# Lower bound loaded first, input and weight steps of layer one moved between units, the last unit by halves, two products swapped

**Profile.** The page is one execution under the profiler, slowest core; times in us unless marked ns, Lnnn a source line. Parts: engine busy times, 40 slices in busy tenths (PEclk is TensorE's granted clock), DMA queues, the critical chain, the costliest instruction groups (busy, mean ns, idle before and its releaser), DMA issues.

```text
span 996.0 us, 11869 instructions
## 1 busy us (share of the span) xinstructions
PE 987.8 (99%) x4390; PEld 822.4 (83%) x4390; DVE 750.8 (75%) x778; ACT 734.0 (74%) x1015; POOL 171.5 (17%) x180
## 2 busy tenths in 40 slices
PE   8999999999999999999999999999999999999998
PEld 7988888888888888888888888888888888888886
DVE  5877678578677766845668798888888878878786
ACT  6876867767767767676777787787787778678764
POOL 3413144233233310001101101201110110110000
PEclk9999999999999999999999999999999999999999
DMA  8533333324344140053430011110200201100112
GB/s 201 124 70 74 85 95 97 113 67 117 121 112 101 71 115 1 1 206 130 166 120 14 1 43 22 21 43 4 40 11 34 43 0 40 31 13 1 22 22 40
DMA packets 158568, 65.45 MB, mean 66 GB/s; under 512 B 138860, under 2 KB 148014, under 8 KB 158510
## 3 DMA queue, kind: packets, MB, share of 16 engines
q1 hardware_dynamic: 152734, 48.27, 20.2%
q0 software_dynamic: 3616, 15.73, 4.1%
q10 hardware_dynamic: 2160, 0.70, 0.3%
HBM read 40.70 MB, written 23.99 MB: 65 GB/s over the span
## 4 chain that ended last, share of the span: by engine, by line
PE 98%; DVE 1%; DMA 0%; ACT 0%; issue 0%; POOL 0%; POOLq 0%; DVEq 0%
PE S L1189 51%; PE U L1176 42%; PE U L1141 4%; DMA extra<-in_lower_bound_dram 0%; PE S L1229 0%; PE U L1107 0%; DVE H L932 0%; PE S L1099 0%; DVE G L937 0%; DVE V L804 0%; ACT extra L619 0%; ACT extra L624 0%; DVE keep L1092 0%; ACT extra L547 0%; DVE keep L959 0%
## 5 line engine op out<-in xcount | busy, mean ns | idle before, releaser
L1189 PE MATMUL S<-G,W_down 128*128 128x512 f32 (+2 forms) x2280 | 560.2, 387 | 0.0
L1189 PEld LDWEIGHTS S<-G,W_down 128*128 128x128 f32 x2280 | 427.9, 188 | 85.4
L1176 PE MATMUL U<-VF,W_up 128*128 128x512 f32 (+1 forms) x1848 | 459.9, 388 | 0.1
L1176 PEld LDWEIGHTS U<-VF,W_up 128*128 128x128 f32 x1848 | 346.4, 188 | 71.6 <-DVE H L919 0.9
L602 ACT ACTIVATE keep<-U 128x512 f32<-128x512 f32 (+1 forms) x352 | 208.9, 594 | 215.6 <-PE U L1176 215.5
L937 DVE TENSOR_TENSOR G<-H,G 128x1024 fp32r<-128x1024 f32 (+3 forms) x208 | 238.4, 1147 | 97.1 <-ACT G L651 96.6
L651 ACT ACTIVATE G<-H 128x1024 fp32r<-128x1024 f32 (+3 forms) x208 | 200.4, 986 | 4.5 <-DVE H L932 2.0
L932 DVE SCALAR_TENSOR_TENSOR H<-H,extra 128x1024 f32<-128x1024 f32 (+1 forms) x96 | 116.4, 1213 | 45.2 <-ACT extra L629 40.1
L919 DVE TENSOR_TENSOR H<-U,keep 128x1024 f32<-128x1024 f32 (+1 forms) x88 | 107.2, 1219 | 49.5 <-ACT keep L602 48.8
L911 DVE TENSOR_TENSOR H<-U,keep 128x1024 f32<-128x1024 f32 (+1 forms) x88 | 106.8, 1213 | 36.3 <-PE U L1176 35.9
L613 ACT ACTIVATE H<-H 128x1024 f32<-128x1024 f32 x80 | 84.4, 1055 | 0.0
(11 more groups left out here) (91 smaller groups left out, 398.4 us busy)
## 6 DMA issues: line engine op xcount, KB each, us to landing
ready_up<-G POOLq DMA_DIRECT2D x8, 896.0 KB, 3.9
W_up<-ready_up SPq DMA_DIRECT2D x8, 896.0 KB, 6.4
extra<-in_f_logit_dram SPq DMA_DIRECT2D x44, 128.0 KB, 3.2
extra<-in_x_dram SPq DMA_DIRECT2D x44, 128.0 KB, 3.2
middle<-sent SPq DMA_DIRECT2D x22, 256.0 KB, 3.4
V<-middle SPq DMA_DIRECT2D x5, 1024.0 KB, 4.9
out_dram<-extra SPq DMA_DIRECT2D x40, 128.0 KB, 2.7
ready_down<-G POOLq DMA_DIRECT2D x8, 512.0 KB, 2.9
```

What stands on the lines that cost most here:

```text
L1176: mm = nc.tensor.matmul(U[:, bank, 0:w], w_form(j, wp, a), v_form(stage, vp, b), start=fresh and i == 0, stop=i == 2, skip_group_check=True)
L1189: return nc.tensor.matmul(S[:, 2 * d + h, 0:w], W_down[:, j, wp, at], g_of(u, e, gp)[:, h * w:(h + 1) * w], start=j == 0 and e == 0 and k ...
```

**Timings so far.**

| part | before |
|---|---|
| median of three runs | 996.93 us |
| the profiled execution, its own time | 997.88 us |
| its span in the profile | 996.0 us |
| TensorE matmul busy | 987.8 us (99%) |
| TensorE busy from 0 to 16.5 us | 12.72 us |
| TensorE busy from 16.5 to 980 us | all but 0.06 us |
| TensorE busy from 980 to 996 us | 11.67 us |
| VectorE, ScalarE, GpSimd busy | 750.8, 734.0, 171.5 us |
| ScalarE's leaky step of layer one (L613), mean of one | 1055 ns |
| chain that ended last | TensorE 98% |

**Reference program.**

```python
sig = 1.0 / (1.0 + np.exp(-f_logit))
f = lower_bound[None, None, :] + (1.0 - lower_bound[None, None, :]) * sig
for t in range(S):
    h = f[:, t] * h + (1.0 - f[:, t]) * x[:, t]
    y[:, t] = h
h = y.reshape(6080, 256) @ w_in
y = np.maximum(0.01 * h, h) @ w_out
h = y @ w2_in
g = np.where(h >= 1, h, np.where(h <= -1, 0.0, (h + 1) ** 2 / 4))
out = g @ w2_out
```

**Patch.** The load of the lower bound goes from GpSimd's queue to the head of SyncE's. GpSimd's three steps for each of the eight weight pairs start at units 3, 8, 11, 16, 19, 24, 27 and 32 (counted from the first Strassen unit) in place of every third unit. In layer one ScalarE makes the high parts of the two double-buffered blocks at the ends of units 3 and 4 of a stage, not 4 and 5, VectorE the low parts in units 4 and 5, not 5 and 6, and the first half of each scan is written at the end of the unit before. The very last unit is added, bent and multiplied by column halves. In the first Strassen unit the second and third product change places.

```diff
-W2_FIRST, W2_STEP = 3, 3
+W2_UNITS = (3, 8, 11, 16, 19, 24, 27, 32)
@@ SyncE
+            sp.dma_start(rows[:, :], lower_bound.rearrange("(k p) -> k p", p=P)).then_inc(s_rows, 16)
             load_first(sp, f_logit, stage_f, 0, slice(0, 2), s_f0[0])
@@ GpSimd
-            pool.dma_start(rows[:, :], lower_bound.rearrange("(k p) -> k p", p=P)).then_inc(s_rows, 16)
...
             def pace(pair, step):
-                pool.wait_ge(s_product, len(PRODUCTS) * (W2_FIRST + W2_STEP * pair + step))
+                pool.wait_ge(s_product, len(PRODUCTS) * (W2_UNITS[pair] + step))
@@ ScalarE, layer one, end of a unit
-                if j in (4, 5):
-                    (double_high if ahead < STAGES1 else double2_high)(ahead, j - 4)
+                if ahead < STAGES1 and j in (3, 4):
+                    double_high(ahead, j - 3)
+                if ahead == STAGES1 and j in (4, 5):
+                    double2_high(ahead, j - 4)
@@ VectorE, layer one, one unit
-                if inputs and j == 3:
-                    scan(ahead, 0)
+                if inputs and j in (3, 6):
+                    scan_half(ahead, j // 3 - 1, 1)
+                    scan_carry(ahead, j // 3 - 1)
                 if inputs and j == 4:
                     sum_early(ahead)
-                if inputs and j == 6:
-                    scan(ahead, 1)
...
-                if inputs and j == 5:
-                    double_low(ahead, 0)
-                if inputs and j == 6:
-                    double_low(ahead, 1)
+                if inputs and j in (4, 5):
+                    double_low(ahead, j - 4)
...
                 if inputs and j in (2, 5):
                     drive(ahead, j // 4)
+                    scan_half(ahead, j // 4, 0)
@@ ScalarE, last unit (new helpers work on one column half h of chunk e)
+            end_ramp(0)
+            end_square(0)
+            act.wait_ge(s_sum, 2 * (END - PLAIN) + end_part(1, 0))
+            keep_product(END, BANK_A, KEEP_U3, 7)
+            end_bend(0)
+            end_high(0, 0)
+            end_ramp(1)
+            end_high(1, 0)
+            end_square(1)
+            end_bend(1)
+            end_high(0, 1)
+            end_high(1, 1)
@@ VectorE, last unit
+            end_add(0, 0)
+            g_low(END - 1, 1)
+            end_add(1, 0)
+            end_clip(0)
+            end_quadratic(0, 0)
+            end_add(0, 1)
+            end_quadratic(1, 0)
+            end_low(0, 0)
+            end_add(1, 1)
+            end_clip(1)
+            end_low(1, 0)
+            end_quadratic(0, 1)
+            end_quadratic(1, 1)
+            end_low(0, 1)
+            end_low(1, 1)
@@ TensorE, first Strassen unit
+                    pe.wait_ge(s_leaky, chunk(u - 1, 0))
+                    product(u, 2)
                     pe.wait_ge(s_leaky, chunk(u - 1, 1))
-                product(u, 1)
-                product(u, 2)
+                    product(u, 1)
@@ TensorE, end
-            down(UNITS - 2, 1)
-            down_last(UNITS - 1)
+                chunks = ((END - 1, 1), (END, 0), (END, 1))
+                for u, e in chunks:
+                    add_part(u, e, 0, range(KH))
+                add_part(END - 1, 1, 1, range(KH))
+                for d in range(KH):
+                    add_part(END, 0, 1, (d,))
+                    add_part(END, 1, 1, (d,))
```

More of the change, by code:

```diff
@@ L134, in build @@
         ROWS = last_w // 4
+        END = UNITS - 1
+        END_PARTS = ((0, 0), (1, 0), (0, 1), (1, 1))
         last_cols = keep[:, 0:KH]
@@ L205, in build @@
         s_out_last = sem("s_out_last")
+        s_finished = sem("s_finished")
         s_copied = sem("s_copied")
@@ L244, in g_of, with part_of, end_part @@
             return G[:, slot, part, 0:n]
+        def part_of(ap, h):
+            return ap[:, h * last_w:(h + 1) * last_w]
+        def end_part(e, h):
+            return END_PARTS.index((e, h)) + 1
         def by_halves(ap):
@@ L745, in _ @@
                     single_high(ahead, 4)
-            for u in range(SECOND, UNITS + 2):
+            for u in range(SECOND, END):
                 s, j = u // PAIRS, u % PAIRS
-                live = u < UNITS
                 ahead = s + 1
-                if live:
-                    keep_product(u, BANK_A, KEEP_M1, 1)
+                keep_product(u, BANK_A, KEEP_M1, 1)
                 if u == SECOND:
                     leaky(u - 1, 1)
-                elif u - 1 < UNITS:
+                else:
@@ L756, in _ @@
                     bend(u - 1)
-                if live:
-                    keep_product(u, BANK_D, KEEP_M5, 3)
-                if SECOND < u <= UNITS:
+                keep_product(u, BANK_D, KEEP_M5, 3)
+                if SECOND < u:
                     g_high(u - 1, 0)
-                after_end = live and j == 0 and u > SECOND
-                if u <= UNITS and not after_end:
+                after_end = j == 0 and u > SECOND
+                if not after_end:
                     g_high(u - 1, 1)
-                if live:
-                    keep_product(u, BANK_A, KEEP_U2, 4)
+                keep_product(u, BANK_A, KEEP_U2, 4)
@@ L766, in _ @@
                 if after_end:
                     g_high(u - 1, 1)
-                if u > SECOND and j == 1 and live:
+                if u > SECOND and j == 1:
                     for i in (0, 1, 2):
                         take(s - 1, i)
-                if live and j in (4, 5) and ahead < STAGES:
+                if j in (4, 5) and ahead < STAGES:
                     double2_high(ahead, j - 4)
-                if live and j == 7 and ahead < STAGES:
+                if j == 7:
                     for i in (0, 1, 2):
@@ L775, in _ @@
                         single_high(ahead, i)
-                if live:
-                    keep_product(u, BANK_A, KEEP_U3, 7)
-                if u > SECOND and j == 1 and live:
+                keep_product(u, BANK_A, KEEP_U3, 7)
+                if u > SECOND and j == 1:
                     take(s - 1, 3)
-                if live and j == 7 and ahead < STAGES:
+                if j == 7:
                     for i in (3, 4):
                         single_high(ahead, i)
-                if live:
-                    ramp(u)
-                    square_ramp(u)
+                ramp(u)
@@ new lines, in _, with end_ramp, end_square @@
+                square_ramp(u)
+            def end_ramp(h):
+                act.wait_ge(s_sum, 2 * (END - PLAIN) + end_part(0, h))
+                if h == 0:
+                    act.wait_ge(s_bent, chunk(END - 1 - SECOND, 0))
+                nc.scalar.activation(part_of(square_of(END, 0), h), part_of(h_of(END, 0), h), ACT.Relu,
+                                     bias=half[:, 0:1], scale=0.5).then_inc(s_ramp, 1)
+            def end_square(h):
+                act.wait_ge(s_ramp, END - SECOND + h + 1)
+                nc.scalar.activation(part_of(square_of(END, 0), h), part_of(square_of(END, 0), h), ACT.Square
+                                     ).then_inc(s_square, 1)
@@ new lines, in end_bend, with end_high @@
+            def end_bend(h):
+                act.wait_ge(s_clip, END - SECOND + h + 1)
+                nc.scalar.activation(part_of(square_of(END, 1), h), part_of(square_of(END, 1), h), ACT.Square,
+                                     bias=half[:, 0:1], scale=0.5).then_inc(s_square, 1)
+            def end_high(e, h):
+                act.wait_ge(s_bent, 2 * (END - SECOND) + end_part(e, h))
+                q = 2 * (END - LAG) + e
+                act.wait_ge(s_down, chunk_end(LAG + (q - G_RING2) // 2, (q - G_RING2) % 2))
+                nc.scalar.activation(part_of(g_of(END, e, HI), h), part_of(h_of(END, e), h), ACT.Copy
+                                     ).then_inc(s_g_high, 1)
@@ new lines, in _ @@
+            keep_product(END, BANK_A, KEEP_M1, 1)
+            bend(END - 1)
+            keep_product(END, BANK_D, KEEP_M5, 3)
+            g_high(END - 1, 0)
+            g_high(END - 1, 1)
+            keep_product(END, BANK_A, KEEP_U2, 4)
+            end_ramp(0)
[6 more added lines that the diff above has]
+            end_high(1, 0)
@@ L951, in turn_last @@
                 stage = STAGES - 1
-                dve.wait_ge(s_down, chunk_end(last_unit(stage) - 1, 1) + 2 * (d + 1))
+                dve.wait_ge(s_finished, d + 1)
                 dve.wait_ge(s_out, 16 * STORES * (stage - STAGES1))
@@ L957, in copy_last @@
             def copy_last(d):
-                dve.wait_ge(s_down, chunk_end(last_unit(STAGES - 1) - 1, 1) + 2 * (KH + d + 1))
+                dve.wait_ge(s_finished, KH + d + 1)
                 nc.vector.tensor_copy(last_cols[:, d, 0:last_w], S[:, 2 * d + 1, 0:last_w]).then_inc(s_copied, 1)
@@ L1058, in _, with end_add @@
                     single_low(ahead, 4)
-            for u in range(SECOND, UNITS + 1):
+            def end_add(e, h):
+                dve.wait_ge(s_g, chunk(END - 1, e))
```

(68 more changed lines are left out.)

**Effect.** The kernel needs nearly the same time, 0.37% more.

The changed kernel took 1000.51 us (median of six runs, 1000.31 to 1002.32) against 996.90 us before (six runs); the ratio is 1.0037, with a 95% interval of 1.0024 to 1.0050. It is slower by 0.37%. The profiled execution of the changed kernel took 1002.32 us by its own time with a span of 1000.5 us; it is the longest of the six, so its lengths are used for mechanisms and the medians for the size.

What follows compares the result with a forecast made beforehand. TensorE was taken to bound the kernel, with gains open only at the two ends and any new TensorE wait costing its full length. 996.9 + 5.2 (four stages' waits) - 0.5 (start) - 0.4 (end) = 1001.2 us, range 999.2 to 1002.6.

Steps and rivals of the forecast that it cites:

- nearly nothing: Layer one: with TensorE idle 0.06 us from 16.5 to 980 us, work taken off VectorE or GpSimd gives back almost no time.
- the two ends alone: Strongest other case: TensorE never waits in layer one, only start and end count, 996.0 us; within 0.2% was given 0.06.
- The wait at the kept product: Unit 4 of four layer-one stages: TensorE wants the first kept product at 215.98, gets it near 217.0; 1.0 us idle.
- the one behind it: Same unit: ScalarE still owes the leaky step and second kept product, so TensorE waits about 0.3 us more.
- The start: First up projection: 1.51 us wait for the bound goes, x transposes' load allows 1.1, ScalarE's weight copy leaves about 0.5 gained.
- The end: Very last unit: column halves hide the 0.45 us wait for the low part, matmuls stay as many; about 0.4 us gained.
- The swap of two products in the first Strassen unit: First Strassen unit: second and third product exchanged, a gain of at most 0.06 us.

**Why the prediction was right.**

The forecast was 1001.2 us, slower, in a range of 999.2 to 1002.6; 1000.51 us was measured, a loss of 3.6 us where 4.3 was forecast.

The main cause of the loss is one wait. ScalarE's copy that makes the high part of the first double-buffered input block was moved to the end of unit 3, but still waits for a sum that VectorE makes in unit 4. ScalarE works in order, so the kept product (its copy of the first product of unit 4 out of PSUM) stands behind it, and TensorE, which was idle for 0.06 us between 16.5 and 980 us before, now waits for that copy: 0.81 us by the profile's wait, 1.2 us with what follows, in each of four stages, 4.8 us in all. Take this wait alone out of the changed kernel and it takes 995.58 us, 0.13% under the kernel before; put only this part of the change into the kernel before and it takes 1003.24 us, 0.64% over, a second wait of 1.2 us in its trace included (below).

The prediction said that TensorE bounds the kernel, so that work taken off VectorE or GpSimd in layer one can bring nearly nothing. That was right: with the blocks' move taken back (the high and low parts of both double-buffered blocks made one unit later again) and all the rest left in, the kernel took 996.09 us, ratio 0.9988 (0.9978 to 0.9997), where the two ends alone had been forecast to give 996.0.

The wait at the kept product was forecast at 1.0 us and the one behind it at 0.3; 0.97 and 0.2 were measured, 1.2 us a stage in place of 1.3, and four stages as forecast (4.8 in place of 5.2 us). The Trainium skill, page "PSUM — Partial Sum Buffer", section "Engine vs sequencer instructions", states that ScalarE's queue is strict FIFO. The trace agrees: the kept product had its input at about 131.9 us and started at 134.77, after the copy ahead of it.

The start, where the load of the lower bound is issued first, was forecast at 0.5 us of gain: 1.1 us, less what ScalarE's weight copy, which ran at 10.63 us before, would lose by waiting for its own load. Over ten runs the bound first alone brought 0.11% (0.01 to 0.20%), 0.7 us by the medians; that holds the forecast and much else. The reason was wrong. In the kernel before the copy ran right behind ScalarE's previous instruction, without a wait; in the changed kernel it ran 1.4 us earlier, at 9.24, so its load had not held it to 10.63, and the first up projection began 1.36 us earlier; with the bound first alone the copy did wait for its load, 1.52 us, but only to 9.91. What remains of the lead varies from execution to execution. Three profiled executions with the bound's load in its old place began the first Strassen unit at 92.56 (the kernel before), 91.83 and 91.33 us; four with the bound first began it at 92.47 (the changed kernel), 92.49, 90.21 and 90.52 us. In the changed kernel ScalarE stood 3.69 us for the weights of the fifth pair, 1.52 us in the kernel before.

The end, where the last unit is worked off by column halves, was forecast at 0.4 us of gain; the traces give 0.42. It was not run alone. The swap of two products in the first Strassen unit was forecast at no more than 0.06 us; it was not run alone either, and no trace shows it. Added up, 4.8 us lost, 0.4 gained at the end and 0.7 at the start make 3.7 us, and 3.6 was measured: the forecast's waits were 0.4 us too long and its gain at the start perhaps 0.2 too small.

What the prediction left out is GpSimd's schedule. It had "nearly nothing" to give, by the trace of the kernel before, and that is true of that trace. But where GpSimd's subtraction of a weight block started about 0.1 us before VectorE subtracted the high part of an input block from the block, TensorE lost 1.2 us (the blocks' move alone) and 1.5 us (the bound first alone), each in one profiled execution. In the four traces in which GpSimd makes the weights at the changed units there was no such wait. Two of them, the changed kernel's among them, still have three meetings of the two engines each, but over a cast of 0.61 us, and TensorE does not wait for them. GpSimd's changed units were never run alone, so their worth in time is not shown.

**What to carry to other kernels.**

Before moving an instruction earlier on an in-order engine, look at every semaphore that it waits for, not at its own length: a copy of 0.6 us held the engine for 3.1 us since one of its waits was not moved with it. A coarse wait (one count for two blocks) is cheap to split, and the split, not the new place, is what makes the early slot usable. Whether the slot is worth having is a second question: with the wait dropped the early copy took 995.58 us, with the copy in its old place 996.09, no difference clear of the noise. Where the bounding engine has no idle time, list for each moved piece who stands behind it and when that one is wanted; a piece whose slack is smaller than the wait costs the difference in full, once for every repeat.

**What the runs showed of the hardware.**

In these traces VectorE's subtraction of two SBUF operands and a GpSimd instruction that reads SBUF shut each other out. VectorE's 128x512 subtraction, 0.68 us by its median, took 2.56 and 2.58 us when GpSimd's 128x896 subtraction (2.13 us) had started 0.12 and 0.09 us ahead of it, and 1.06 to 1.08 us when a cast of GpSimd's (0.61 us) had started 0.08 to 0.10 us ahead of it (six times, in two traces). In every one of these meetings it ended 0.54 or 0.55 us behind the GpSimd instruction, not much under its own length, as if it had started only then. The other way round, GpSimd's 128x896 subtraction, started 0.41 us behind VectorE's, took 2.40 us, and its 128x512 subtraction, started 0.46 us before VectorE's had ended, 1.62 us in place of 1.30. VectorE's add with one operand in PSUM keeps its 1.2 us beside GpSimd's 128x896 subtraction (129.24 us in the changed kernel). The Trainium skill, page "SBUF — State Buffer", section "Who interferes with whom", states that a VectorE instruction with two SBUF inputs contends with a GpSimd instruction that reads SBUF, and that the shared pair is an exclusive lock. These traces agree. So a meeting of two engines off the critical path can hang on a tenth of a microsecond, and in one profiled execution a lead of 2 us from the start was taken back further on, 1.5 us of it by such a meeting.
